# Moving and parting steps between the last token group and the first expert of an attention, MLP and mixture-of-experts kernel

## The edit

It does these things: `first_rows_early(1)` is issued ahead of the last ranks, with `first_rows_early(0)`; the copy `x2T[:, 1]` is parted in 256 and 128 columns, and the logits wait for the second only at their last product; the low half of rows 1 (`last_low(1)`) takes the place of the last group's `gate_value`, which goes behind the selection matrices; each selection matrix and low half has a count of its own; the last scatter to `slots` waits for the gate values; three matmuls whose result is not read follow `project_last`; 160 semaphore increments (10 in each of the 16 turns) stand in TensorE's program in the last stage with MLP work; and the waits for the last scatters move from GpSimd to SyncE.

```diff
--- before.py
+++ after.py
@@ -23,6 +23,7 @@
     C = 64
     NL = 6
     NMASK = 5
+    PAGE_PAD = 160
     NG = N // (2 * P)
     GB = NG // B
     CH = 4
@@ -231,6 +232,7 @@
         xl_ready = [sem(f"xl_ready{n}") for n in range(2)]
         h_done, relu_ready, g_ready = sem("h_done"), sem("relu_ready"), sem("g_ready")
         y_first = sem("y_first")
+        spaced = sem("spaced")
         gh_ready, gl_ready, y_step, y_done = sem("gh_ready"), sem("gl_ready"), sem("y_step"), sem("y_done")
         x2_ready, x2t_done, x2t_ready = sem("x2_ready"), sem("x2t_done"), sem("x2t_ready")
         lg_done, lm_ready, ex_ready, oh_ready = sem("lg_done"), sem("lm_ready"), sem("ex_ready"), sem("oh_ready")
@@ -453,6 +455,8 @@
                     load_rows(e + 2, m)
                 for c in range(CH):
                     load_part(n + c)
+            for m in range(MT):
+                sp.wait_ge(scat2[m], 16 * NE)
 
 
         @block.gpsimd
@@ -515,6 +519,8 @@
                         pool.wait_ge(ld_early, 16 * MT)
                     for m in range(2):
                         pool.wait_ge(slot_ready, g + 1)
+                        if g == NG - 1:
+                            pool.wait_ge(gate_chain, NCH * NG)
                         pool.sem_inc(passed["pool"], 1)
                         nc.gpsimd.indirect_dma_start(
                             out=slots, out_offset=bass.IndirectOffsetOnAxis(ap=slot_u[:, m:m + 1], axis=0),
@@ -535,12 +541,10 @@
                         out=out, out_offset=bass.IndirectOffsetOnAxis(ap=GT[e % NGT][:, m, 1:2].bitcast(U32), axis=0),
                         in_=YO[m], in_offset=None, bounds_check=N - 1, oob_is_err=False).then_inc(scat2[m], 16)
 
-                for m in range(MT):
-                    pool.wait_ge(scat2[m], 16 * (e + 1))
-                    pool.sem_inc(yo_free[m], 1)
-
-            for m in range(MT):
-                pool.wait_ge(scat2[m], 16 * NE)
+                if e < NE - 1:
+                    for m in range(MT):
+                        pool.wait_ge(scat2[m], 16 * (e + 1))
+                        pool.sem_inc(yo_free[m], 1)
 
 
         @block.tensor
@@ -684,6 +688,11 @@
                                                 start=f == 0 and n == 0, stop=f == NF - 1 and n == 2)
                 last.then_inc(y_step, 1)
 
+            def place(n):
+
+                for _ in range(n):
+                    pe.sem_inc(spaced, 1)
+
             def project_last():
 
                 g, fs = NG - 1, range(NF - PL, NF)
@@ -714,6 +723,8 @@
                     pe.wait_ge(ld_gate, 16)
                 pe.wait_ge((x2t_ready, x2tb_ready)[m], 1)
                 for c in range(KM):
+                    if (m, c) == (1, KM - 1):
+                        pe.wait_ge(x2tb_ready, 2)
                     last = nc.tensor.matmul(bank[0][:, m * NE:(m + 1) * NE], x2T[:, m, c * P:(c + 1) * P],
                                             gate_sb[:, c, :], start=m == 0 and c == 0, stop=m == 1 and c == KM - 1,
                                             skip_group_check=True)
@@ -765,6 +776,8 @@
                     if (i, s) == (1, 0):
                         level(1, 1, 0)
                         diagonal(1, 1)
+                    if i == NG:
+                        place(PAGE_PAD // NF)
                     if attn:
                         attention(i, s, False)
                     if mlp:
@@ -782,6 +795,7 @@
                         pe.wait_ge(ld_early, 16 * MT)
                         pe.wait_ge(relu_ready, NF * NG)
                         first_rows_early(0)
+                        first_rows_early(1)
                     g = part(found, RANKS)
                     if g is not None:
                         if attn:
@@ -789,6 +803,8 @@
                         ranks(g)
                 if i == NG:
                     project_last()
+                    pe.wait_ge(relu_ready, NF * NG)
+                    unread(3)
 
             pe.wait_ge(made, 1)
             pipeline(pe, body)
@@ -803,18 +819,18 @@
             def first_rows_late(q):
 
                 for n in range(2):
+                    if q == 0:
+                        pe.wait_ge(chosen_ready, n + 1)
+                        pe.wait_ge(x2l_ready, n + 1)
                     for x in (X2H, X2L):
                         last = nc.tensor.matmul(bank[XB0[q]][:, 0:CAP], x[:, n, q * P:(q + 1) * P],
                                                 chosen[n], start=False, stop=n == 1 and x is X2L,
                                                 skip_group_check=True)
                 last.then_inc(xt2_done, 1)
 
-            for m in range(1, MT):
-                first_rows_early(m)
+            first_rows_early(2)
             pe.wait_ge(slot_ready, NG)
             nc.tensor.matmul(bank[6][:, 0:NE], ones[:, :], earlier[:, 0, :], start=True, stop=True).then_inc(count_done, 1)
-            pe.wait_ge(chosen_ready, 1)
-            pe.wait_ge(x2l_ready, 2)
             for q in range(KM):
                 first_rows_late(q)
             pe.wait_ge(counted, 1)
@@ -1226,6 +1242,10 @@
             def tiles(x):
                 return x[:, 0:2 * NE].rearrange("p (m e) -> p m e", m=2)
 
+            def last_low(m):
+                dve.wait_ge(x2h_ready, m + 1)
+                tt(X2L[:, m, :], X2[:, m, 0:DM], X2H[:, m, :].bitcast(F32), ALU.subtract).then_inc(x2l_ready, 1)
+
             def last_rows():
 
                 dve.wait_ge(y_step, NF * NG)
@@ -1233,11 +1253,10 @@
                 nc.vector.tensor_copy(X2[:, 1, 0:DM], bank[7][:, 0:DM]).then_inc(x2b_ready, 1)
                 dve.wait_ge(x2t_done, 2)
                 dve.wait_ge(dotted, 2 * NE * (NG - 1))
-                nc.vector.tensor_copy(x2T[:, 1, :], bank[1][:, 0:DM]).then_inc(x2tb_ready, 1)
+                for cols in (slice(0, 2 * P), slice(2 * P, DM)):
+                    nc.vector.tensor_copy(x2T[:, 1, cols], bank[1][:, cols]).then_inc(x2tb_ready, 1)
                 dve.wait_ge(x2b_ready, 1)
-                for m in range(2):
-                    dve.wait_ge(x2h_ready, m + 1)
-                    tt(X2L[:, m, :], X2[:, m, 0:DM], X2H[:, m, :].bitcast(F32), ALU.subtract).then_inc(x2l_ready, 1)
+                last_low(0)
 
             def choose(g):
                 n = [0]
@@ -1266,7 +1285,7 @@
                 assert n[0] == 4
 
             def gate_value(g):
-                n = [4]
+                n = [4 if g < NG - 1 else NCH - 3]
 
                 def link(ins):
                     n[0] += 1
@@ -1280,10 +1299,10 @@
                 link(nc.vector.tensor_scalar_add(den2, den, 1e-9))
                 nc.vector.tensor_copy(rows_of(g)[:, :, DM + 1].bitcast(U32), tok)
                 link(nc.vector.reciprocal(rows_of(g)[:, :, DM], den2))
-                assert n[0] == 7
+                assert n[0] == (7 if g < NG - 1 else NCH)
 
             def place(g):
-                n = [7]
+                n = [7 if g < NG - 1 else 4]
 
                 def link(ins):
                     n[0] += 1
@@ -1295,10 +1314,10 @@
                 link(tt(pr[:, :, :], oh[:, :, :], tiles(bank[1]), ALU.mult))
                 nc.vector.tensor_reduce(pos, pr[:, :, :], AX.X, ALU.add).then_inc(rank_used, 1)
                 dve.wait_ge(rank_used, g + 1)
-                assert n[0] == 8
+                assert n[0] == (8 if g < NG - 1 else 5)
 
             def fill(g):
-                n = [8]
+                n = [8 if g < NG - 1 else 5]
 
                 def link(ins):
                     n[0] += 1
@@ -1318,7 +1337,7 @@
                     tt(slot_f, pos, pen, ALU.add).then_inc(gate_chain, 1)
                     tt(slot_u[:, :], pos, pen, ALU.add)
                     tt(earlier[:, 0, :], earlier[:, 1, :], oh[:, 1, :], ALU.add).then_inc(slot_ready, 1)
-                assert n[0] == NCH
+                assert n[0] == (NCH if g < NG - 1 else NCH - 3)
 
             def split_low_expert(e, c):
                 if e >= NE:
@@ -1344,7 +1363,10 @@
                         choose(part(found, CHOOSE))
                     placed = part(found, PLACE)
                     if placed is not None:
-                        gate_value(placed)
+                        if placed < NG - 1:
+                            gate_value(placed)
+                        else:
+                            last_low(1)
                         place(placed)
                     n, k = due(i, s) if attn else (None, None)
                     if k is not None and k < NL:
@@ -1405,10 +1427,10 @@
                 tt(GT[e % NGT][:, m, :].bitcast(U32), tail, tail, ALU.bitwise_or).then_inc(gt_ready[m], 1)
 
             dve.wait_ge(places_ready, 1)
-            dve.wait_ge(gate_chain, NCH * NG)
+            dve.wait_ge(gate_chain, NCH * NG - 3)
             for n in range(2):
-                last = nc.vector.tensor_scalar(chosen[n], places, slot_f[:, n:n + 1], None, ALU.is_equal)
-            last.then_inc(chosen_ready, 1)
```

(2 more changed lines are left out.)

## The program it belongs to

```python
def _attn_ref(r, k, v, w, u):          # 2 batches, 8 heads, 768 steps, 48 wide
    for t in range(S):
        cur = np.einsum('bhd,bhe->bhde', u[None] * kt, vt)
        y[:, :, t] = np.einsum('bhd,bhde->bhe', rt, state + cur)
        state = wt[:, :, :, None] * state + np.einsum('bhd,bhe->bhde', kt, vt)

def _moe_ref(x, w_in, w_out):          # 1536 tokens, 384 -> 2048 -> 384
    r = np.maximum(x @ w_in, 0.0)
    return (r * r) @ w_out

def _moe2_ref(x, w_gate, w1, w2, capacity):   # 8 experts, 384 -> 1024 -> 384
    logits = x @ w_gate
    expert_idx = np.argmax(logits, axis=1)
    probs = np.exp(logits - logits.max(-1, keepdims=True))
    probs /= probs.sum(-1, keepdims=True) + 1e-09
    gate_w = probs[np.arange(N), expert_idx]
    for i in range(N):                 # a token's place among its expert's
        e = expert_idx[i]
        if counts[e] < capacity:       # capacity 384
            disp[e, counts[e]] = x[i]
            pos[i] = counts[e]; counts[e] += 1; keep[i] = True
    h = np.maximum(np.einsum('ecd,edf->ecf', disp, w1), 0.0)
    y = np.einsum('ecf,efd->ecd', h, w2)
    out[i] = gate_w[i] * y[expert_idx[i], pos[i]]   # for kept tokens
```

## Baseline

| | before |
|---|---|
| time, median of 3 runs | 469.66 us (467.79 to 470.15) |
| the profiled execution | 468.2 us, its span 466.2 us |
| PE busy (share of the span) | 440.6 us (95%) |
| PEld busy | 418.8 us (90%) |
| DVE busy | 313.3 us (67%) |
| ACT busy | 251.4 us (54%) |
| POOL busy | 52.4 us (11%) |
| share of PE in the chain that ended last | 83% |

### Its profile

The page is one execution under the profiler, slowest core; times in us unless marked ns, Lnnn a source line. Parts: engine busy times, 40 slices in busy tenths (PEclk is TensorE's granted clock), DMA queues, the critical chain, the costliest instruction groups (busy, mean ns, idle before and its releaser), DMA issues.

```text
span 466.2 us, 15105 instructions
## 1 busy us (share of the span) xinstructions
PE 440.6 (95%) x6263; PEld 418.8 (90%) x6263; DVE 313.3 (67%) x786; ACT 251.4 (54%) x515; POOL 52.4 (11%) x64
## 2 busy tenths in 40 slices
PE   4799999999999999999999999989999789999993
PEld 3688999999999999999999999989998679899993
DVE  4988955866687767787768648566548976678410
ACT  2265765446544664456356565572548865686420
POOL 6000000000000100010001000211030423421201
PEclk9999999999999999999999999988999999999998
DMA  7717976760410131000000094524676999420000
GB/s 259 276 63 257 334 241 244 279 235 4 147 45 1 37 116 76 3 36 4 3 3 19 20 312 164 170 85 136 225 240 184 340 332 279 142 60 1 30 17 27
DMA packets 35644, 63.44 MB, mean 136 GB/s; under 512 B 3980, under 2 KB 21950, under 8 KB 35568
## 3 DMA queue, kind: packets, MB, share of 16 engines
q1 hardware_dynamic: 33264, 57.88, 36.9%
q0 software_dynamic: 2304, 4.47, 2.6%
HBM read 50.77 MB, written 14.19 MB: 139 GB/s over the span
## 4 chain that ended last, share of the span: by engine, by line
PE 83%; DVE 9%; issue 3%; ACT 2%; DMA 1%; SPq 0%; POOL 0%; DVEq 0%; POOLq 0%; ACTq 0%
PE bank L683 21%; PE bank L669 20%; PE pair L588 6%; PE bank L885 5%; PE bank L838 4%; PE pair L550 3%; PE pair L853 3%; PE bank L853 3%; PE bank L892 3%; PE pair L838 3%; DVE KRW L1153 2%; DVE AD L1172 2%; DVE W L1122 2%; PE pair L609 2%; PE pair L644 1%
## 5 line engine op out<-in xcount | busy, mean ns | idle before, releaser
L669 PE MATMUL bank<-XH,W 128*128 128x256 f32 x576 | 119.0, 283 | 0.0
L683 PE MATMUL bank<-W,GH 128*128 128x384 f32 x372 | 98.9, 347 | 0.0
L669 PEld LDWEIGHTS bank<-XH,W 128*128 128x128 f32 x576 | 94.6, 188 | 0.7
L669 PE MATMUL bank<-XL,W 128*128 128x256 f32 x288 | 80.5, 280 | 0.0
L1018 ACT ACTIVATE RB<-bank 128x256 f32<-128x256 f32 x96 | 36.7, 382 | 55.8 <-PE bank L669 55.2
L683 PEld LDWEIGHTS bank<-W,GH 128*128 128x128 f32 x372 | 62.0, 188 | 1.2
L683 PE MATMUL bank<-W,GL 128*128 128x384 f32 x186 | 62.7, 337 | 0.0
L1209 DVE TENSOR_TENSOR GL<-GG,GH 128x256 fp32r<-128x256 f32 x96 | 40.4, 421 | 28.9 <-ACT GH L924 28.4
L924 ACT ACTIVATE GH<-GG 128x256 fp32r<-128x256 f32 x96 | 40.1, 418 | 36.1 <-PE bank L683 34.4
L588 PE MATMUL pair<-KRW 48*64 48x32 f32 (+1 forms) x2304 | 46.1, 228 | 10.9 <-DMA KRW<-in_krw 5.7
L588 PEld LDWEIGHTS pair<-KRW 48*64 48x64 f32 (+1 forms) x2304 | 40.4, 142 | 17.6 <-DVE KRW L1154 6.8
(11 more groups left out here) (162 smaller groups left out, 693.7 us busy)
## 6 DMA issues: line engine op xcount, KB each, us to landing
raw<-in_moe_w SPq DMA_DIRECT2D x23, 768.0 KB, 7.6
stage<-in_moe_w SPq DMA_DIRECT2D x9, 768.0 KB, 7.6
KRW<-in_krw SPq DMA_DIRECT2D x12, 512.0 KB, 6.3
slots<-X SPq DMA_DIRECT2D x8, 579.0 KB, 5.6
VV<-in_v SPq DMA_DIRECT2D x12, 288.0 KB, 6.9
KRW<-in_krw SPq DMA_DIRECT2D x12, 256.0 KB, 6.5
stage<-in_moe_w_in SPq DMA_DIRECT2D x4, 768.0 KB, 6.9
stage<-in_moe_w_out SPq DMA_DIRECT2D x4, 768.0 KB, 7.2
```

What stands on the lines that cost most here:

```text
L669: last = nc.tensor.matmul(bank[4 + f % 2][:, 0:2 * P], win[wa][:, c, f * P:(f + 1) * P], xa[:, c, :], start=n == 0, stop=n == 3 * KM - 1)
L683: last = nc.tensor.matmul(bank[6 + m][:, 0:DM], ga[(NF * g + f) % G3][:, cols], wout[wa][:, f, :], start=f == 0 and n == 0, stop=f == NF - ...
```

## On the chip

New time over old: 0.9892, so faster.

The changed kernel takes 463.36 us (median of 6 runs, 462.22 to 467.28) against 469.31 us before (6 runs, 467.79 to 470.28): a ratio of 0.9892 with a 95% interval of 0.9858 to 0.9927, or 5.9 us less by the medians. In two later series of 17 and 13 runs the kernel before took 468.17 and 468.23 us; the changed kernel was not run again beside them, so about 1 us of the 5.9 us can be scatter between series. The forecast was 467.9 us. The profiled execution took 462.32 us, its span is 460.2 us (before 466.2 us).

The account below looks back on a forecast made before the run. TensorE was taken to set the pace almost throughout, except from the last projection to the first expert. Gains of 1.1, 0.1, 0.4 and 0.1 us summed to 1.7 us, giving 467.9 us, range 465.8 to 469.9.

Parts of the forecast that it names:

- the chain ahead of the first expert: From the last token group's projection, about 308 us, to the first expert: a chain over PE, VectorE and ScalarE sets the pace.
- the clock: Gap after the last projection: three unread matmuls and tile 1 may partly keep PE's pace for 12 late matmuls; 0.4 us gained.
- the parted copy with the low half: Ahead of the first expert: parting the row copy and taking a low half off the path adds about 0.1 us.
- the experts' code: Code placement priced at zero, because PE shows no wait for code.
- the end wait: Behind the last scatter: moving the end wait to SyncE saves 0.1 us.
- tile 1 moved ahead of the ranks: Before the first expert: late rows, held by PE's early rows, start at about 315.0 instead of 316.08; 1.1 us gained.
- The feared delay of the ranks: Ahead of the first expert: tile 1's matmuls may hold the ranks back by 0.2 us.
- 160 increments could cost up to 9.6 us: Last PE-bound stage: 0.06 us per unhidden increment would give 477.6 us; expected to hide; slower by over 0.5% had chance 0.11.

## Afterwards

### Why the prediction was wrong

The prediction was 467.9 us, 1.7 us below before. Measured were 463.4 us, 5.9 us below before. The direction was right, and the chain ahead of the first expert was read rightly; but four terms of the sum were too small: the clock (0.4 us), the parted copy with the low half (0.1 us), the experts' code (zero) and the end wait (0.1 us), the last two by a reading that fails.

**The main cause of the measured outcome** is that TensorE reaches the first expert sooner. From the last transposes of rows to the first matmul of expert 0 it took 10.55 us before and 7.66 us after, 2.89 us less. The other parts are the end wait, 1.86 us, and the stretch of experts 0 to 3, 1.17 us, where the change alters only the place of the code. The sum, 5.9 us, is the difference of these two traces (6.0 us between their spans); the medians differ by 5.9 us too, but the kernel before took 468.2 us in two later series and not 469.3 us, so that the agreement is in part luck.

- *"The late rows wait for TensorE, and tile 1 moved ahead of the ranks gains 1.1 us."* Right in its mechanism. With this move alone in the kernel before, the late rows started 5.86 us after the last transposes instead of 7.26 us, 1.4 us gained, part of it from the ranks and tile 2 running at the faster clock. The feared delay of the ranks did not come: they started 3.39 us after the last transposes instead of 3.40 us with this move alone, and 3.27 us with all of the change.
- *"The matmuls added to the gap may keep the clock up in part: 0.4 us."* This step failed in its size and in its object. The clock did not rise in part, it is at one of two levels: the granted clock of 310 to 320 us was 0.66 on average before, at 0.50 for 6.8 us of it, and 1.00 after. The 12 late matmuls, to the start of expert 0, took 2.31 us instead of 3.29 us, which is 0.98 us by itself. Of the two fillings, tile 1 is the one that did it: without the three unread matmuls the stretch was 7.66 us all the same, with the clock at 1.00; with tile 1 behind the ranks again it was 10.62 us, with the clock at 0.50 in the traced execution. The Trainium skill, "TensorE: Matmul & The Clock Gate", section "What's actually happening", describes the same two levels: the gate's resting state is half speed, and activity lifts it. The traces agree in the levels, 0.50 and 1.00. The rows for this were in the forecast: the same four matmuls took 0.69 us ahead of the pause and 1.20 us behind it. They should have been taken for all work up to expert 0, not for a part of it.
- *"The parted copy and the moved low half bring 0.1 us."* With tile 1's move alone the stretch was 8.17 us, with all of the change 7.66 us: 0.5 us. About 0.13 us are the logits (the largest logit was taken 1.94 us after the last transposes instead of 2.07 us). The rest is the count that each selection matrix now has of its own. The late rows start 0.47 us after the first matrix begins instead of 0.81 us. The forecast let them start with the first matrix and then booked that gain under the move of tile 1.
- *"Code placement is priced at zero, as TensorE shows no wait for code."* This reading failed. TensorE pauses where it branches into experts, and the pauses depend on where the code lies. The trace of before books 2.34 us of idle TensorE ahead of expert 3 to VectorE's weight split:

```profile
366.32 1.76 DVE L1122 TENSOR_TENSOR W<-stage,W 128x1536 fp32r<-128x1536 f32 x1 [0.47 <-ACT W L924]
...
368.06 0.86 PE L892 MATMUL bank<-W,HL 128*128 128x384 f32 x4
...
369.07 1.75 DVE L1122 TENSOR_TENSOR W<-stage,W 128x1536 fp32r<-128x1536 f32 x1
...
371.26 0.47 PE L853 MATMUL pair<-W,XH 128*128 128x512 f32 x1 [2.34 <-DVE W L1122]
```

  But these matmuls of L853 need the expert's first part of the weights, which the split of 366.32 had finished at 368.08; that of 369.07 is the second part. TensorE had all that it needed when its own work ended at 368.92. What remains is that it branches into another expert there. In the changed kernel, where the same two parts are split at 363.93 and 366.68, the same place shows no releaser:

```profile
368.32 0.48 PE L869 MATMUL pair<-W,XH 128*128 128x512 f32 x1 [1.71 <-issue]
```

  With the increments alone taken out of the changed kernel, expert 0 to expert 4 took 64.91 us; with 160 of them it took 63.50, 63.78 and 63.75 us in three traces, with 416 63.94 us; the other three traces without them have 64.67, 65.15 and 64.20 us. The mean difference is 1.0 us. Only the place of the code differs there, so the pauses depend on it. In length they differ less: ahead of and within experts 2 to 4 they add up to 3.05 to 4.29 us in the four traces without increments and to 3.21 to 3.69 us in the four with them. The 1.17 us between before and changed are pauses (4.29 us against 3.21 us); with the increments alone taken out, the 1.41 us lost were a fall of the clock.

  That the pauses are waits for instructions to arrive is inferred, but the DMA records point to it. The page of before counts 57 packets in an instruction queue, 0.93 MB, so 16 KB each. One of them starts between 367.8 and 367.9 us, ahead of the pause that ends at 371.26. The DMA view of this 0.1 us gives its packets, MB and share (60.2% of 16 engines' 0.1 us are 0.96 us):

```profile
q8 instruction: 1, 0.02, 60.2%
```

  In the changed kernel one starts between 364.9 and 365.0 us, ahead of the pause that ends at 368.32, and takes 0.97 us:

```profile
q8 instruction: 1, 0.02, 60.9%
```

  So TensorE goes on 2.5 us and 2.4 us after such a packet has landed. In seven of the eight traces it is 2.3 to 2.5 us at this place; in the eighth, without the increments, the pause stands within expert 2 and ends 1.3 us after the landing. What fills the time between landing and matmul, and for which engine a packet is, no record names. The Trainium skill, "Runtime: NRT & Kernel Launch", section "Instruction fetch mechanics", says that code comes in blocks of 256 instructions and that a taken branch to a block that isn't loaded has to wait for a transfer. By that block size, as an estimate, 256 instructions more should leave the pauses as they are, and the traces agree: 0.88, 1.88 and 0.93 us with 416 increments, 0.80, 1.71 and 0.70 us with 160. In three of four traces without the increments the clock also fell to 0.50 at experts 3 or 4, at a cost of 1.4 to 1.6 us each; in none of the four traces with them. Whether the place of the code brings these falls about, or chance, is not shown.
- *"The end wait moved to SyncE saves 0.1 us."* This was too small by a factor of 19. With this part alone the kernel before took 466.1 us instead of 468.17 us, and from the last copy to the end of the span 5.08 us instead of 6.94 us. The forecast looked at the last row of the timeline, a scatter at 460.13, and gave no reason for its 0.1 us. The span ended 6.1 us after that scatter was issued, but its data had been moved by 462.2 us: for the last 4.0 us nothing in the profile is busy. With the wait on SyncE this empty time is 2.1 us. That was the sign to look at. Why a wait at the end of GpSimd's program comes later than one on SyncE was not found out; the edit also takes away three increments behind the last waits, and the two were not tried apart.
- *"160 increments could cost up to 9.6 us, if they don't hide."* They hide, as expected: the last MLP stage took 32.55 us with and without them. But the price for each unhidden one, 0.06 us, was too low: with 26 a turn instead of 10, a turn took 4.11 us instead of 2.11 us, at least 0.125 us for each, and the kernel 494.8 us.

The order of the gains by certainty: the end wait shows in eight traces, with no overlap, and in the time of its own run. The clock and the move of tile 1 show in traces both ways (put in alone, taken out alone). But the time of the kernel with tile 1's move alone fell by only 0.8 us (467.46 against 468.23 us): its traced execution lost 1.4 us again when the clock fell at expert 4, and that this was so in the other runs isn't shown. The fall itself differs between executions of one kernel, as far as the mean clocks tell: with tile 1 behind the ranks, three executions had a mean clock of 0.991 or 0.992 and took 465.8 to 466.2 us, two had 0.997 and 0.998 and took 463.5 and 464.3 us. The changed kernel had 0.998 in four of six, 462.2 to 463.6 us.

### What to carry to other kernels

Where a serial stretch holds TensorE back, read the granted clock of that stretch first: if it is at 0.50, work that fills a short pause can be worth more than its own time, as all matmuls behind it run slower until the clock is back (here 3.29 us against 2.31 us for the 12 late ones). When a row books TensorE's idle time to an engine just where the program branches, check in the code that the wait really needs that instruction; if it does not, look for packets of the instruction queue ahead of the pause, move the code by some instructions and look again. Compare the time from the last visible instruction to the end of the span among kernels, and try the wait for the last transfers on SyncE, which took 1.8 to 1.9 us off here.

### What the runs showed of the hardware that was not expected

- Semaphore increments in TensorE's program are free up to a point: 10 in a turn of 2.11 us cost nothing that the 32.55 us of the stage would show, 26 nearly doubled the turn to 4.11 us. That is 0.125 us for each of the 16 more. How many between 10 and 26 would have hidden was not tried; if it is more than 10, those that do not hide cost more than 0.125 us each.
- A pause can go with a loss beyond its length. In the kernel before, TensorE idled for 0.65 us and for 0.59 us within 4 us, and the clock was at 0.50 for 6.8 us. With the second stretch filled it held in five traces of five. But the second pause did not bring the fall about by its length in this trace, as the clock fell just as that pause began, at 311.6 us:

```profile
311.50:311.60 0.10, 0.10 (x2) 0.00 (x0) 0.08 (x1) 0.10 (x2) 0.00 (x0) 1.00 0.00 0
311.70:311.80 0.10, 0.00 (x0) 0.00 (x0) 0.08 (x2) 0.10 (x1) 0.00 (x0) 0.50 0.00 0
```

  With the same code in the kernel that only has its end wait moved, it fell at 313.5 us, 0.8 us after the pause, and for 3.4 us. What in this stretch decides when the clock falls stays open.
- TensorE paused for 1.62 us in the middle of straight code, between matmuls of the same expert, in the kernel without the increments.
- With the waits for the last transfers on GpSimd instead of SyncE, the span ended 1.8 to 1.9 us later after the last copy (6.89 and 6.94 us in two traces against 5.04 to 5.14 us in six), though the last bytes had moved 2.9 to 3.0 us after that copy in either case.
